# The product of W3 and the last weights, computed half a block per head inside attention

**Trace summary.** How to read it: one execution, slowest core, us unless ns; L and a number is a source line. 1 busy time by engine, 2 the same in 40 slices (tenths; PEclk the granted TensorE clock), 3 DMA queues, 4 the chain that set the end, 5 groups by cost and what they waited for, 6 DMA issues and landing times.

```text
span 784.2 us, 11231 instructions
## 1 busy us (share of the span) xinstructions
PE 756.1 (96%) x3680; PEld 625.5 (80%) x3680; DVE 459.7 (59%) x809; ACT 369.3 (47%) x686; POOL 238.9 (30%) x150
## 2 busy tenths in 40 slices
PE   3999999999989899999999999999999999999998
PEld 2788888887778778888888888888887888888886
DVE  4899999999979821277565675666675201210220
ACT  2889998898879933353232232322342211211211
POOL 3347665575566663662021020210112000000000
PEclk9999999999989999999999999999999999999999
DMA  5353334333532223233010110101010000001001
GB/s 148 80 119 82 87 91 113 78 83 85 120 114 61 67 91 107 81 109 106 1 53 1 54 54 0 53 1 53 1 53 1 1 35 20 1 14 40 0 0 54
DMA packets 17680, 45.37 MB, mean 58 GB/s; under 512 B 4946, under 2 KB 6994, under 8 KB 17650
## 3 DMA queue, kind: packets, MB, share of 16 engines
q1 hardware_dynamic: 17650, 44.99, 20.7%
HBM read 37.75 MB, written 3.19 MB: 52 GB/s over the span
## 4 chain that ended last, share of the span: by engine, by line
PE 81%; DVE 7%; ACT 4%; issue 4%; DMA 2%; SPq 1%; POOL 0%; DVEq 0%; ACTq 0%
PE psum L986 54%; PE psum L1073 8%; PE psum L940 6%; PE psum L927 5%; PE psum L916 3%; DVE top L745 3%; PE psum L910 3%; ACT prob L524 2%; DVE pt_lo L759 1%; ACT pt_hi L540 1%; DVE x_lo L863 1%; PE psum L901 1%; DMA stage<-in_w_out 1%; DMA raw<-in_qk 1%; DVE qm L738 1%
## 5 line engine op out<-in xcount | busy, mean ns | idle before, releaser
L759 DVE TENSOR_TENSOR pt_lo<-psum,pt_hi 128x384 fp32r<-128x384 f32 x192 | 97.8, 549 | 12.7 <-ACT pt_hi L540 11.2
L524 ACT ACTIVATE prob<-psum,exp_at 128x768 f32<-128x768 f32 x96 | 96.3, 1003 | 11.2 <-DVE exp_at L752 11.1
L540 ACT ACTIVATE pt_hi<-psum 128x384 fp32r<-128x384 f32 x192 | 84.3, 494 | 20.3 <-PE psum L927 18.9
L745 DVE TENSOR_REDUCE top<-psum 128x1 f32<-128x768 f32 x96 | 90.9, 947 | 4.2 <-PE psum L916 4.0
L632 ACT ACTIVATE relu<-psum 128x512 f32<-128x512 f32 x48 | 28.6, 598 | 131.4 <-PE psum L986 131.4
L986 PE MATMUL psum<-x_hi,w_c 128*128 128x512 f32 (+1 forms) x288 | 88.7, 389 | 0.0
L986 PE MATMUL psum<-x_hi,w_b 128*128 128x512 f32 (+1 forms) x288 | 88.7, 389 | 0.0
L927 PE MATMUL psum<-ident,prob 128*128 128x128 f32 x576 | 83.8, 280 | 4.2 <-DVE pt_lo L759 3.9
L886 DVE TENSOR_TENSOR ab<-psum,a_sb 128x512 f32<-128x512 f32 x24 | 16.6, 691 | 117.8 <-ACT a_sb L682 117.8
L840 DVE SCALAR_TENSOR_TENSOR relu<-psum,relu 128x512 f32<-128x512 f32 x48 | 33.1, 689 | 84.8 <-ACT relu L632 79.8
L403 POOL TENSOR_TENSOR w_b<-stage,w_b 128x1024 fp32r<-128x1024 f32 x18 | 43.7, 2427 | 122.9 <-ACT w_b L551 122.2
(11 more groups left out here) (91 smaller groups left out, 1460.0 us busy)
## 6 DMA issues: line engine op xcount, KB each, us to landing
raw<-in_qk SPq DMA_DIRECT2D x30, 384.0 KB, 5.2
stage<-in_w_out SPq DMA_DIRECT2D x12, 512.0 KB, 3.3
stage<-in_w3t SPq DMA_DIRECT2D x8, 512.0 KB, 3.9
stage<-in_w_in SPq DMA_DIRECT2D x8, 512.0 KB, 3.2
stage<-in_w SPq DMA_DIRECT2D x8, 512.0 KB, 3.3
raw_v<-in_v SPq DMA_DIRECT2D x16, 192.0 KB, 2.7
qm<-both_hi SPq DMA_DIRECT2D x16, 192.0 KB, 2.7
r_sb<-r_rows SPq DMA_DIRECT2D x16, 192.0 KB, 5.4
```

Source lines behind the costliest of these rows:

```text
L524: act.activation(prob[:, t % 3], score[t % 2], ACT.Exp, bias=exp_at[:, t % 2, 1:2], scale=exp_at[:, t % 2, 0:1], accum_out=rsum[:, (t // 6 ...
L540: act.activation(pt_hi[:, u % 2, 3 * part:3 * part + 3, (t % 3) * P:(t % 3 + 1) * P], turned[part].rearrange("p (j q) -> p j q", j=3), ACT ...
L745: dve.tensor_reduce(top[:, t % 2, 1:2], score[t % 2], AX.X, ALU.max, negate=True).then_inc(top_done, 1)
L759: dve.tensor_tensor(pt_lo[at], turned[part].rearrange("p (j q) -> p j q", j=3), pt_hi[at].bitcast(F32), ALU.subtract).then_inc(pt_lo_done, 1)
```

**Starting point.**

| | before |
|---|---|
| median of 3 runs | 784.94 us (783.82 to 785.97) |
| the profiled execution's own time | 785.99 us |
| its span in the profile | 784.2 us |
| mean granted TensorE clock | 0.996 |
| TensorE matmul busy | 756.1 us (96%) |
| VectorE busy | 459.7 us (59%) |
| ScalarE busy | 369.3 us (47%) |
| GpSimd busy | 238.9 us (30%) |
| chain that ended last | PE 81%, DVE 7%, ACT 4%, issue 4%, DMA 2% |

**Computes.**

```python
q_bucket = np.sum(((q @ proj) > 0) * powers, axis=-1)      # 6 bits; the same for k
scores = np.where(q_bucket == k_bucket, scale * q @ k.T, -1e9)
x = softmax(scores) @ v                                    # to (1536, 512)
h = np.maximum(x @ w_in, 0.0)                              # w_in (512, 2048)
y = (s * (h * h) + b) @ w_out                              # w_out (2048, 512)
out = ((y @ w1) * (y @ w2)) @ w3 @ w_out2                  # w1, w2 (512, 1024), w3 (1024, 1024), w_out2 (1024, 512)
```

**Modification.** The product is split into 16 halves of 256 columns. From the second pair on, each of the 14 heads does one half in its blocks 2 to 5, six matmuls in each, ahead of the weighted sum, in the PSUM bank that the hash bits also use; ScalarE copies each half to `wc_raw` in SBUF. The last block of the product is computed whole after attention. The splits of the last weights move from pairs 6 and 7 to pair 0, and one block of W3 is loaded and split in each pair. The high and low parts of the product are written during the first layer (ScalarE, and GpSimd in VectorE's place). The attention loops are unrolled, `x_raw` keeps every pair, and VectorE waits for the zeros of y at its first addition to y instead of before the first hidden units.

```diff
@@ TensorE
+            def fused_terms(i, cols):
+                k = i % 2
+                return [(w[k][:, j], o[:, j, cols]) for j in range(FT)
+                        for w, o in ((w3_hi, wo2_lo), (w3_lo, wo2_hi), (w3_hi, wo2_hi))]
+
+            def fused_part(g, part, bits):
+                if part == 0:
+                    pe.wait_ge(w_lo_done, W3 + g // 2 + 1)
+                    pe.wait_ge(bits_done, bits)
+                    after(pe, wc_raw_done, g)
+                terms = fused_terms(g // 2, slice((g % 2) * FC, (g % 2 + 1) * FC))
+                for i in range(6 * part, 6 * part + 6):
+                    mm = pe.matmul(wc_ps, terms[i][0], terms[i][1], start=(i == 0), stop=(i == len(terms) - 1))
+                if part == 3:
+                    mm.then_inc(wc_mm_done, 1)
...
                             pe.wait_ge(bits_done, 2 * h + 2)
+                            after(pe, wc_raw_done, h - 2)
...
                         dots(h + 1, 1 - k, t % 6)
+                    if not first and t % 6 > 1:
+                        fused_part(h - 2, t % 6 - 2, min(2 * h + 4, 2 * HEADS))
                     if not (first and t < 3):
                         weighted(u - 1, t // 3 + 3, t % 3, 2 * pr + (t // 3 - 1) // 2)
...
-            for k in range(2):
-                fused(k, k)
-            with pe.Fori(1, FT // 2) as ip:
-                for k in range(2):
-                    pe.wait_ge(wc_lo_done, 2 * ip + k - 1)
-                    fused(2 * ip + k, k)
+            pe.wait_ge(w_lo_done, W3 + FT)
+            product(2, fused_terms(FT - 1, slice(0, DM))).then_inc(wc_mm_done, 1)
@@ ScalarE
+            def wc_copy(g):
+                act.wait_ge(wc_mm_done, g + 1)
+                act.activation(wc_raw[:, g // 2, (g % 2) * FC:(g % 2 + 1) * FC], wc_ps,
+                               ACT.Copy).then_inc(wc_raw_done, 1)
...
-                    if before_last and t in (1, 7):
-                        w = t // 6
-                        w_high(w, 1, w, high(w_a, w))
-                    if last and t in (3, 4):
-                        w = t - 1
-                        w_high(w, 2, w % 2, high(w_a, w))
-                    if last and t in (9, 10):
-                        k = t - 9
-                        w_high(W3 + k, 3, k, high(w_b, k))
+                    if first and t in (1, 2, 6, 8):
+                        w = (1, 2, 6, 8).index(t)
+                        w_high(w, w // 2 + 1, w % 2, high(w_a, w))
+                    if (first and t == 11) or (last and t == 5) or (not (first or last) and t == 8):
+                        w_high(W3 + pr, (W3 + pr) // 2 + 1, pr % 2, high(w_b, pr % 2))
+                    if last and t == 8:
+                        act.wait_ge(k_lo_done, HEADS)
+                        w_high(of_layer(0), of_layer(0) // 2 + 1, 0, high(w_c, 0))
+                    if t % 6 == 5 and not first:
+                        wc_copy(h - 2)
...
+                    if first and k in (2, 3):
+                        for i in range(4 * k - 8, 4 * k - 4):
+                            wc_high(i)
@@ GpSimd
             for k in range(4):
                 w_low(W12_A + k, high(w_a, k), low(w_a, k), k % 2)
+            for i in range(FT):
+                pool.wait_ge(wc_hi_done, i + 1)
+                pool.tensor_tensor(wc_lo[:, i], wc_raw[:, i], wc_hi[:, i].bitcast(F32),
+                                   ALU.subtract).then_inc(wc_lo_done, 1)
@@ VectorE
-            dve.wait_ge(y_zero, 1)
...
-            def add_y(n, t):
+            def add_y(n, t, first=False):
+                if first:
+                    dve.wait_ge(y_zero, 1)
```

More of the change, by code:

```diff
@@ L55, in attention_mlp @@
         w_b = sb("w_b", [P, 4 * WCH], FR)
+        with ExitStack() as before_split:
+            wc_raw = sb("wc_raw", [P, FT, DM], F32, before_split)
+        wc_lo = sb("wc_lo", [P, FT, DM], FR)
         x_hi = sb("x_hi", [P, KT, TOK], FR)
+        with ExitStack() as before_split:
+            x_raw_flat = sb("x_raw", [P, KT * TOK], F32, before_split)
         x_lo = sb("x_lo", [P, KT, TOK], FR)
@@ L72, in attention_mlp @@
             o_sum = sb("o_sum", [P, 2, HALF], F32, a)
-            x_raw = sb("x_raw", [P, SEQ], F32, a)
             scale_col = sb("scale_col", [P, 1], F32, a)
@@ L89, in attention_mlp @@
         wc_hi = sb("wc_hi", [P, FT, DM], FR)
-        wc_lo = sb("wc_lo", [P, FT, DM], FR)
         with ExitStack() as c:
@@ L137, in attention_mlp @@
         m_ps = psum[:, 7, 0:HALF]
+        wc_ps = psum[:, 7, 0:FC]
         r_rows = nc.dram_tensor("r_rows", [HEADS, SEQ], F32)
@@ L192, in attention_mlp @@
         wc_mm_done = sem("wc_mm_done")
+        wc_raw_done = sem("wc_raw_done")
         wc_hi_done = sem("wc_hi_done")
@@ L269, in _, with pair @@
             load_qk(3, 1)
-            def pair(pr, last=False):
+            for w in range(2):
+                load_w(w, w, w_out2[:, w * WCH:(w + 1) * WCH])
+            def pair(pr, first=False, last=False):
                 for k in range(2):
@@ L278, in pair @@
                         load_v(h + 2, k)
+                    if first and k == 0:
+                        load_w(2, 0, w_out2[:, 2 * WCH:3 * WCH])
+                    if first and k == 1:
+                        load_w(W3, 0, w3t[0])
+                    if not first and k == 0:
+                        load_w(W3 + pr, pr % 2, w3t[pr])
+                    if last and k == 0:
+                        load_w(of_layer(0), 0, w_in[0])
                     if last and k == 1:
-                        load_w(W3 + 1, 1, w3t[1])
+                        load_w(of_layer(0) + 1, 1, w_out[0])
                     sums_out(h, k, pr)
-                    if not last:
+                    if h + 4 < HEADS:
                         load_qk(h + 4, k)
-                    elif k == 0:
-                        load_w(W3, 0, w3t[0])
+                    if first and k == 0:
+                        load_w(3, 1, w_out2[:, 3 * WCH:4 * WCH])
                     sums_in(h, k, pr)
@@ L289, in rows_of_chunk @@
                 return w[bass.ds(c, 1)].rearrange("o p n -> (o p) n")
-            pair(0)
-            for pr in range(1, PAIRS - 2):
+            pair(0, first=True)
+            for pr in range(1, PAIRS - 1):
                 pair(pr)
-            for w in range(2):
-                load_w(w, w, w_out2[:, w * WCH:(w + 1) * WCH])
-            for k in range(2):
[L297 to L303, removed]
-            pair(PAIRS - 1, last=True)
-            with sp.Fori(1, FT // 2) as ip:
-                for k in range(2):
[L307 to L310, removed]
+            pair(PAIRS - 1, last=True)
+            load_w(of_layer(1), 0, w_in[1])
+            load_w(of_layer(1) + 1, 1, w_out[1])
             for k in range(4):
@@ L388, in x_of @@
                 third = slice(3 * (unit % 2), 3 * (unit % 2) + 3)
-                pool.tensor_tensor(x_raw[rows, at].rearrange("d (j p) -> d j p", p=P),
+                pool.tensor_tensor(x_raw_flat[rows, pr * SEQ:(pr + 1) * SEQ][:, at].rearrange("d (j p) -> d j p", p=P),
                                    o_sum[rows, unit % 2].rearrange("d (j p) -> d j p", p=P),
@@ L395, in x_low @@
                 pool.wait_ge(x_hi_done, pr + 1)
-                at = bass.ds(pr * SEQ, SEQ)
-                pool.tensor_tensor(x_lo_flat[:, at], x_raw[:, :], x_hi_flat[:, at].bitcast(F32),
+                at = slice(pr * SEQ, (pr + 1) * SEQ)
+                pool.tensor_tensor(x_lo_flat[:, at], x_raw_flat[:, at], x_hi_flat[:, at].bitcast(F32),
                                    ALU.subtract).then_inc(x_lo_done, 1)
@@ L414, in w_out2_low, with w3_low, pair @@
                 pool.wait_ge(w_lo_done, w + 1)
-            def pair(pr, first=False, last=False, before_last=False):
+            def w3_low(i):
+                w_low(W3 + i, high(w_b, i % 2), low(w_b, i % 2), i % 2)
+                pool.wait_ge(w_lo_done, W3 + i + 1)
+            def pair(pr, first=False, last=False):
+                if first:
+                    w_out2_low(0)
                 if not first:
@@ L422, in pair @@
                     pool.wait_ge(x_done, 4 * pr - 1)
-                if before_last:
-                    w_out2_low(0)
                 if not last:
@@ L427, in pair @@
                     pool.wait_ge(q_scaled, 2 * pr + 4)
+                if first:
+                    w_out2_low(1)
                 if not first:
@@ L431, in pair @@
                 if last:
-                    w_out2_low(2)
-                    w_out2_low(3)
+                    w3_low(pr)
                 if not last:
@@ L438, in pair @@
                     pool.wait_ge(k_lo_done, 2 * pr + 3)
+                if first:
+                    w_out2_low(2)
                 if not first:
@@ L446, in pair @@
                 pool.wait_ge(x_done, 4 * pr + 1)
-                if before_last:
-                    w_out2_low(1)
-                if not (last or before_last):
+                if first:
+                    w_out2_low(3)
```

(61 more changed lines are left out.)

**Effect.** Faster: a run takes 1.5% less time than it did.

| | before | after |
|---|---|---|
| median, first comparison | 785.46 us (4 runs) | 773.13 us (772.21 to 774.08, 4 runs) |
| ratio to before | | 0.9845, 95% interval 0.9828 to 0.9862 |
| the profiled execution's own time | 785.99 us | 772.37 us |
| its span in the profile | 784.2 us | 770.5 us |
| mean granted TensorE clock | 0.996 | 0.998 |

The change makes the kernel 12 us faster. The last three lines are one sum over the spans of the two profiled executions: +22.6 in attention, -38.2 in the product, +1.9 in the layers, -13.7 us in all; the medians moved by 12.3 us. The 5.5 us are 24 matmuls at 0.228 us each.

A forecast was written before the change was run, and what follows sets the result against it. The prediction took TensorE to bound attention, so moved work pays only as far as it fills TensorE's waits. Its terms: 784.9 - 38.2 + 27 - 3.5 + 1 = 771 us, range 762 to 782.

The forecast's parts named there:

- 38.2 us leave the stage behind attention: Behind attention, the product's 192 matmuls, 43.7 us, shrink to 24, 5.5 us, so 38.2 us leave the path.
- the 1 us of new wait: Behind attention, the remaining product just about covers the splitting of the last x, with up to 1 us of new wait.
- A small matmul costs 0.12 us: Inside attention, each of 336 added 256-column matmuls costs 0.35 less 0.228, 0.12 us: 41 us of new TensorE work.
- Attention grows by 27 us, as 60% of 23.5 us of waits are filled: In attention, 41 us of new work fills 14 us of at most 23.5 us of TensorE waits, so attention grows 27 us.
- The need of a block: In attention, TensorE needs 2.05 + 0.30 = 2.35 us per block of 2.63 us, leaving about 0.28 us of waiting.
- 3.5 us come back because the splits of the last weights move: At 220 to 240 us the clock was 0.83; moving the splits begun just before to the first pair returns 3.5 us.
- The later wait for the zeros touches only VectorE, off the path: The later zeros of y touch VectorE only, off the path, with no time in the sum.

**Why the prediction was right, and where its steps failed.**

The forecast was 771 us, 762 to 782, and faster; the kernel took 773.13 us, a ratio of 0.9845 (0.9828 to 0.9862). The main cause of the gain is the one forecast: 336 small matmuls, 0.12 us each and 40 us in all, run in time in which TensorE had waited for other engines inside attention. With the product alone put back behind attention (all eight blocks of it computed from the last two blocks of W3) the kernel took 792.8 us, 19.6 us more than the changed kernel's 773.1 us. A head of that kernel is 16.15 us long, and with 24 small matmuls, 2.88 us of work, it is 17.31 us: 1.16 us longer, so that 1.7 us of each 2.88 cost nothing.

- **38.2 us leave the stage behind attention: held.** 43.7 us became 5.5 us, and the last block of the product still covers the splitting of the last x; the 1 us of new wait that was allowed there did not come (without the zeros, and with the four splits cut, it was 0.3 and 0.4 us).
- **A small matmul costs 0.12 us: held.** Six of them take 0.72 us in the chain of waits. The difference of two rows at the same clock gave the price of a shape that stood nowhere by itself.
- **Attention grows by 27 us, as 60% of 23.5 us of waits are filled: the term was mis-sized in both factors.** The need of a block had been put together from its cheapest pieces, 2.35 us. The chain of waits of the kernel before has a block with bit products, from its transposes to the next ones, and a plain block behind it:

```profile
102.78 0.65 PE psum L927 x6
...
105.03 0.90 PE psum L940 x4
105.93 0.66 PE psum L927 x6
...
107.98 0.66 PE psum L927 x6
```

  The weighted sum behind a bit product takes 0.90 us and not 0.70 us, the block 3.15 us, and plain blocks there take 2.05 to 2.14 us where nothing holds them up, about 2.07 us, so the need is about (4 x 2.07 + 2 x 3.15) / 6 = 2.43 us and the wait 0.20 us of the 2.63 us that a block lasted, not 0.28. All of it was filled: the new need, (4 x 2.77 + 2 x 3.13) / 6 = 2.89 us, is the measured 17.31 / 6 = 2.89 us, and TensorE shows no gap between 100 and 200 us. A head grew from 15.76 to 17.31 us, by 1.55 us, and 14 of them by 22 us. So 84 waits of 0.20 us, about 17 us, were there and all filled, where 60% of 23.5 us, 14 us, had been reckoned.
- **3.5 us come back because the splits of the last weights move: failed.** The old stall went, but the splits made new ones. In the kernel before, ScalarE waited 2.44 us for a late load; with that load alone issued earlier it took 782.4 us, 2.6 us less. In the changed kernel the four splits of 2.4 us make GpSimd late with the low part of a k; TensorE waits 1.65 us for it, and the granted clock is 0.62 in the next 4 us. With those GpSimd operations cut to a few columns the wait and the slow clock were gone and the kernel took 770.9 us, 2.2 us less, though the intervals of the two ratios touch. At block 24, two pairs into attention, the changed kernel is 8.1 us late, of which the small matmuls of two heads make 3.1 us. The 5.0 us left about cancel what the old stall cost from block 72 on: the head there took 20.0 us instead of about 15.7 us, and the next one 1.3 us more than its like.
- **The W3 splits were not priced.** Behind attention they ran under 43.7 us of TensorE work. Among the heads they cost 0.4 us a head when nothing covers them: with the product behind attention and W3 splits among the heads a head takes 16.15 us, with most of these splits cut 15.75 us, and the kernel 788.5 us instead of 792.8 us. With the small matmuls TensorE is the limit, and they are covered again. The W3 splits are a good half (4.2 us) of the 7.7 us by which everything in the change but the product's place makes the kernel slower by itself; so the product's place is worth more, 19.6 us, than the change, 12 us. The unrolled loops have no part in it: the kernel before with them took 785.06 us, a ratio of 1.0004 (0.9988 to 1.002).
- **The later wait for the zeros touches only VectorE, off the path: failed.** VectorE's first units now run beside GpSimd's memset of 5.24 us, and an operation of 0.55 us took 5.29 us, until the memset's end. TensorE waited 1.3 us for what came of it, and the layers are 1.9 us longer than before. Without the memset the operation took 0.55 us, the wait was gone, and all behind attention took 467.0 us instead of 468.4 us; the kernel's 772.2 us are within the spread of the changed kernel's 773.1 us.

That the sum came within 2 us is partly luck, because errors cancelled. In the spans of the two profiled executions the growth by the small matmuls was 5.3 us smaller than forecast (21.7 us for 27); the rest of attention grew by 0.9 us where 3.5 us were to come back, 4.4 us worse; the 1 us allowed for a new wait did not come; and the layers took 1.9 us that stood in no term. Together these errors are zero, and forecast and spans both give -13.7 us. The largest term, the 38.2 us that leave, and the way the new work is absorbed were right by their mechanism.

What the runs leave open: whether ScalarE's 1.1 us or GpSimd's 2.4 us a pair lengthens the heads by 0.4 us, and what costs the time in the first two pairs. With the product behind attention block 24 starts 8.2 us later than in the kernel before, of which the four GpSimd splits explain about 2 us. The start itself varies: block 12 began at 53.5 us there and at 51.5 and 51.9 us in two kernels whose work up to that block is the same.

**What to carry to other kernels.**

Work of the bounding engine can be worth moving even if it grows (here 38 us became 40 us), when it lands among waits of that engine; its value is the waits filled, and these are the measured length of a block less the need of a whole block as the chain shows it, with its dearer variants, not a sum of the cheapest pieces. Helpers that move along (splits, copies, loads) have to be priced where they land: an engine that works through its list in order and is 2 us late with one operand costs the bounding engine the wait and, here, a slower clock behind it. And a wait that is relaxed lets two engines run side by side that had not before, so look at whether both work on SBUF.

**What the runs showed of the hardware.**

- A TensorE wait of 1.65 us, at 56 us of the changed kernel, was followed by 4 us at a granted clock of 0.62, partly at the lower of the two levels, 1.2 GHz: the weighted sum of four matmuls took 1.54 us on the chain there, against 0.90 us elsewhere. Without the wait the same 4 us ran at 1.00. The wait of 2.12 us in the kernel before, which ended at 220.7 us, was followed by 4 us at 0.50 (224 to 228 us). But a wait of this length is not always followed by a slower clock. Near the end of attention in the kernel with the product behind it, 1.84 us of wait were followed by 1.00, and in the same place of the kernel with most W3 splits cut as well, 1.83 us of wait by 0.57. The wait and the busy time by stretch, for the first and then for the second:

```profile
279.84 0.41 PE L938 MATMUL psum<-pt_hi,vs 128*128 128x384 f32 x1 [1.84 <-issue]
278.00:282.00 4.00, 2.16 (x14) 1.97 (x14) 2.35 (x6) 3.83 (x8) 2.46 (x3) 1.00 0.00 0
280.00:284.00 4.00, 3.76 (x24) 3.02 (x23) 2.56 (x8) 2.79 (x7) 3.46 (x2) 1.00 0.02 1
...
273.04 0.41 PE L945 MATMUL psum<-pt_hi,vs 128*128 128x384 f32 x1 [1.83 <-issue]
274.00:278.00 4.00, 4.00 (x20) 3.88 (x18) 1.95 (x6) 2.18 (x6) 2.66 (x2) 0.57 0.02 1
```
- A VectorE tensor_scalar from SBUF to SBUF in float32 took 5.29 us beside a GpSimd memset that had begun 0.24 us earlier, and ended 0.28 us after it; alone it took 0.55 us. The scalar_tensor_tensor in front of it, with one operand in PSUM, took its usual 0.69 us although the memset began within it. Beside GpSimd's splits the same thing happens on a smaller scale: in the kernel before, a tensor_scalar that began at 337.22 us took 1.91 us and ended 0.29 us after a pair of splits. The Trainium skill, page "SBUF — State Buffer", section "Who interferes with whom", says that the two engines share a port pair as an exclusive lock which the first comer holds for its whole instruction, and names tensor_scalar among the operations that can take it, in the modes that use both ports. The trace agrees, with 5.29 us against 0.55 us; it does not show the mode.
- 256 moving columns cost 0.12 us and 512 cost 0.228 us in these float32r products, each matmul with its own weight load, so halving a block's width cost only 5% (40.3 us for the work of 38.2 us).
